# Queries loaded in runs of eight rows, and a tile's query stacks held together

### Which function is being tuned?

```python
# q, k, v: (2, 8, 768, 64); block 32, window 16
k_sum, v_sum = k.reshape(B, H, 24, 32, D).max(3), v.reshape(B, H, 24, 32, D).mean(3)
scores = concat([where(|i - j| < 16, q @ k.T / 8, -1e9), q @ k_sum.T / 8 + log(32)])
x = softmax(scores) @ concat([v, v_sum])          # (1536, 512)
expert = argmax(normalised(x) @ normalised(emb).T / tau)      # 8 experts
x = gate * (relu(x @ w1[expert]) @ w2[expert])    # 512 -> 1024 -> 512
h = x @ w_in                                      # 512 -> 2048
out = (P(h) / (Q(h) + 1e-6)) @ w_out              # P of degree 3, Q of degree 2
```

### Which lines change?

A query tile is loaded with partition (head, group of 8 rows) and 8 consecutive rows on each, in place of one row of every head on each partition. A transposed stack then holds 4 of the 8 rows of all heads, so both stacks are needed before a tile's first unit; `QS` holds two whole tiles, and the copies put every group of 4 rows at a stride of 8. TensorE transposes a tile's second stack at its preceding tile's first unit and the first stack a unit later. The second query split of GpSimd comes ahead of the first window. To make room `xT` has one buffer, and `mask` and `XT_second` move.

```diff
-        XT_second = Region(ra.at).take("XT_second", [P, 2, DM], F32R)
-        xT = ra.take("xT", [P, 2, KC, P], F32)
+        XT_second = Region(ra.at - 2 * H * D * 4).take("XT_second", [P, 2, DM], F32R)
+        xT = ra.take("xT", [P, KC, P], F32)
+        mask = ra.take("mask", [P, VARIANTS, KEYS + NSUM], F32)
...
-        QS = top_end.take("QS", [P, 2, 4, P], F32R)
+        QS = top_end.take("QS", [P, 2, H * P], F32R)
...
+        def qs_dst(v):
+            T, j = divmod(v, 2)
+            return QS[:, T % 2, :].rearrange("c (n r) -> c n r", r=RUN)[:, :, 4 * j:4 * j + 4]
+
+        def qs_src(j):
+            return bank[6 + j][:, :].rearrange("c (r n) -> c n r", r=4)
...
-                sp.dma_start(heads(qraw[:, T % 2, :]),
-                             q[b, :, t * P:(t + 1) * P, :].rearrange("h p d -> p h d")).then_inc(q_in[T % 2], 16)
+                sp.dma_start(qraw[:, T % 2, :],
+                             q[b, :, t * P:(t + 1) * P, :].rearrange("h (g r) d -> h g (r d)", r=RUN)).then_inc(q_in[T % 2], 16)
...
             split_q(0)
+            split_q(1)
             windows(0, 0)
             windows(0, 1)
-            split_q(1)
             windows(1, 0)
...
             def query_stack(v):
-                act.wait_ge(q_mm, v + 1)
-                if v >= 2:
-                    act.wait_ge(s_mm, 4 * v - 4)
-                A_.copy(pair(QS, v % 2), bank[6][:, :]).then_inc(qs_act, 1)
+                act.wait_ge(q_mm[0], v // 2 + 1)
+                if v >= 4:
+                    act.wait_ge(s_mm, H * (v // 2 - 1))
+                A_.copy(qs_dst(v), qs_src(0)).then_inc(qs_act, 1)
...
-                if T >= 2:
-                    act.wait_ge(lg_mm, T - 1)
+                if T >= 1:
+                    act.wait_ge(lg_mm, T)
...
-                V.tensor_copy(pair(QS, v % 2), bank[7][:, :]).then_inc(qs_dve, 1)
+                V.tensor_copy(qs_dst(v), qs_src(1)).then_inc(qs_dve, 1)
...
-                if u % 4 == 1 and 5 <= u and (u + 1) // 2 < STACKS:
-                    query_stack((u + 1) // 2)
+                if u % 4 == 1 and (u + 5) // 2 < STACKS:
+                    query_stack((u + 5) // 2)
...
-                wait_qs(pe, u // 2)
+                if p == 0:
+                    wait_qs(pe, 2 * T)
+                    wait_qs(pe, 2 * T + 1)
...
-                if u % 4 == 3 and (u + 3) // 2 < STACKS:
-                    query_stack((u + 3) // 2)
...
+                if u % 4 == 0 and (u + 6) // 2 < STACKS:
+                    query_stack((u + 6) // 2)
```

More of the change, by code:

```diff
@@ L52, in moe_mlp_kernel @@
     KB = KEYS - KA
+    RUN = 8
     PAIRS = H // 2
@@ L193, in moe_mlp_kernel @@
         es = top_end.take("es", [P, 3, 2 * KEYS], F32)
-        mask = top_end.take("mask", [P, VARIANTS, KEYS + NSUM], F32)
         assert top_end.at <= 229312
@@ L263, in moe_mlp_kernel @@
         kws_in = [[sem(f"kws_in{r}{half}") for half in range(2)] for r in range(2)]
-        q_mm, qs_act, qs_dve = sem("q_mm"), sem("qs_act"), sem("qs_dve")
+        q_mm = [sem("q_mm_even"), sem("q_mm_odd")]
+        qs_act, qs_dve = sem("qs_act"), sem("qs_dve")
         s_mm, s_read, exp_done = sem("s_mm"), sem("s_read"), sem("exp_done")
@@ L385, in halves_of @@
             return 2 * ch + 2 if ch < PER else f // (UF // CHUNKS // 2) + 1
-        def pair(t, s):
-            return t[:, s].rearrange("p a n -> p (a n)")
         block = ctx.enter_context(nc.Block())
@@ L574, in split_q @@
                 if T >= 2:
-                    pool.wait_ge(q_mm, 2 * (T - 1))
+                    pool.wait_ge(q_mm[0], T - 1)
+                    pool.wait_ge(q_mm[1], T - 1)
                 G_.tensor_copy(qhl[:, r, :, 0, :], heads(qraw[:, r, :])).then_inc(pool_chain, 1)
@@ L843, in x_columns @@
                 act.wait_ge(x_mm, T + 1)
-                if T >= 2:
-                    act.wait_ge(lg_mm, T - 1)
-                A_.copy(pair(xT, T % 2), bank[x_bank(T)][:, :]).then_inc(xt_done, 1)
+                if T >= 1:
+                    act.wait_ge(lg_mm, T)
+                A_.copy(xT[:, :, :].rearrange("p k n -> p (k n)"), bank[x_bank(T)][:, :]).then_inc(xt_done, 1)
             def square_sum(T):
@@ L1116, in query_stack @@
             def query_stack(v):
-                dve.wait_ge(q_mm, v + 1)
-                if v >= 2:
-                    dve.wait_ge(s_mm, 4 * v - 4)
-                V.tensor_copy(pair(QS, v % 2), bank[7][:, :]).then_inc(qs_dve, 1)
+                dve.wait_ge(q_mm[1], v // 2 + 1)
+                if v >= 4:
+                    dve.wait_ge(s_mm, H * (v // 2 - 1))
+                V.tensor_copy(qs_dst(v), qs_src(1)).then_inc(qs_dve, 1)
             def scored(u, i):
@@ L1533, in key_maxima @@
                 if g == 2:
-                    wait_qs(pe, 3)
+                    wait_qs(pe, 5)
                 transpose(bank[(6, 6, 7)[g]][:, g % 2 * P:(g % 2 + 1) * P], KMX[:, g, :, :].rearrange("p a d -> p (a d)").bitcast(F32))\
@@ L1539, in query_stack @@
                 T, j = divmod(v, 2)
-                if j == 0:
-                    pe.wait_ge(q_split, T + 1)
+                pe.wait_ge(q_split, T + 1)
                 if v >= 2:
@@ L1545, in query_stack @@
                     pe.wait_ge(xt_done, T - 2)
-                if v == 5:
+                if v == 7:
                     pe.wait_ge(ks_sb, KG)
-                if j == 1 and T >= 3:
-                    pe.wait_ge(lg_read, T - 2)
+                if j == 1 and T >= 4:
+                    pe.wait_ge(lg_read, T - 3)
                 for s in range(4):
@@ L1552, in query_stack @@
                                      qhl[:, T % 2, 4 * j + s, :, :].rearrange("p a d -> p (a d)").bitcast(F32))
-                last.then_inc(q_mm, 1)
+                last.then_inc(q_mm[j], 1)
             def keep_warm(b_, n):
@@ L1569, in scores @@
                     for keys in (KW, KWs):
-                        last = T_.matmul(bank[u % 2][:, i * 2 * P:i * 2 * P + KEYS], QS[:, u // 2 % 2, 2 * (u % 2) + i, :],
+                        last = T_.matmul(bank[u % 2][:, i * 2 * P:i * 2 * P + KEYS], QS[:, r, (2 * p + i) * P:(2 * p + i + 1) * P],
                                          keys[:, r, 2 * p + i, :], start=(keys is KW), stop=(keys is KWs))
@@ L1613, in logits @@
             def logits(T):
-                wait_qs(pe, min(2 * T + 5, STACKS - 1))
+                wait_qs(pe, min(2 * T + 7, STACKS - 1))
                 if T >= 1:
@@ L1618, in logits @@
                 for kc in range(KC):
-                    last = T_.matmul(bank[7][:, 0:E], xT[:, T % 2, kc, :], ET[:, kc, :],
+                    last = T_.matmul(bank[7][:, 0:E], xT[:, kc, :], ET[:, kc, :],
                                      start=(kc == 0), stop=(kc == KC - 1))
```

### What did one profiled run look like?

The page is one execution under the profiler, slowest core; times in us unless marked ns, Lnnn a source line. Parts: engine busy times, 40 slices in busy tenths (PEclk is TensorE's granted clock), DMA queues, the critical chain, the costliest instruction groups (busy, mean ns, idle before and its releaser), DMA issues.

```text
span 680.5 us, 11274 instructions
## 1 busy us (share of the span) xinstructions
PE 647.4 (95%) x3377; PEld 541.1 (80%) x3377; DVE 473.6 (70%) x944; ACT 405.9 (60%) x762; POOL 154.8 (23%) x198
## 2 busy tenths in 40 slices
PE   5997999979999999999999999999999999999997
PEld 5687899967777787888888888888888888888885
DVE  6875556737756973143234278999988899898886
ACT  6675667725565774244244277866676666766663
POOL 3669767616000022311102102001020000110000
PEclk9998989979999999999999999999999999999999
DMA  8878598648749994276106402001010000010001
GB/s 294 250 201 207 141 232 188 198 148 325 301 164 340 332 354 119 48 245 206 63 32 216 157 16 62 1 16 32 16 62 2 15 1 1 23 41 0 1 1 62
DMA packets 57226, 86.93 MB, mean 128 GB/s; under 512 B 32632, under 2 KB 32648, under 8 KB 56016
## 3 DMA queue, kind: packets, MB, share of 16 engines
q1 hardware_dynamic: 50272, 65.96, 31.4%
q0 software_dynamic: 6448, 20.22, 9.0%
q10 hardware_dynamic: 448, 0.02, 0.0%
HBM read 63.50 MB, written 13.74 MB: 114 GB/s over the span
## 4 chain that ended last, share of the span: by engine, by line
PE 70%; DMA 14%; ACT 3%; POOL 3%; DVE 3%; SPq 3%; issue 3%; DVEq 0%; ACTq 0%; POOLq 0%
PE bank L1782 20%; PE bank L1797 19%; PE bank L1745 10%; PE bank L1724 9%; DMA raw_late<-in_moe_w_dram 7%; PE bank L1496 6%; DMA KWs<-KW 3%; PE bank L1596 2%; ACT weights L881 2%; PE bank L1570 2%; DVE weights L1242 2%; DMA kraw<-in_k_dram 1%; PE bank L1598 1%; PE bank L1619 1%; SPq L422 1%
## 5 line engine op out<-in xcount | busy, mean ns | idle before, releaser
L1782 PE MATMUL bank<-X2T,weights 128*128 128x512 f32 x576 | 143.1, 397 | 0.0
L1797 PE MATMUL bank<-weights,G 128*128 128x512 f32 x576 | 139.3, 391 | 1.8 <-DVE G L1242 1.8
L1797 PEld LDWEIGHTS bank<-weights,G 128*128 128x128 f32 x576 | 108.0, 188 | 26.4 <-DVE G L1242 2.6
L1782 PEld LDWEIGHTS bank<-X2T,weights 128*128 128x128 f32 x576 | 107.7, 188 | 24.9
L1745 PE MATMUL bank<-weights,HT 128*128 (+1 forms) x456 | 111.2, 398 | 2.3 <-DVE HT L1242 2.3
L1724 PE MATMUL bank<-weights,XT 128*128 (+1 forms) x432 | 108.7, 400 | 4.4 <-DVE weights L1242 2.3
L1745 PEld LDWEIGHTS bank<-weights,HT 128*128 128x128 f32 x456 | 84.2, 188 | 22.0 <-issue 3.0
L1724 PEld LDWEIGHTS bank<-weights,XT 128*128 128x128 f32 x432 | 79.6, 188 | 24.2 <-issue 5.6
L933 ACT ACTIVATE qd<-bank,coef 128x512 f32<-128x512 f32 x48 | 33.1, 689 | 75.7 <-PE bank L1782 75.6
L1242 DVE TENSOR_TENSOR HT<-bank,HT 128x512 fp32r<-128x512 f32 x38 | 24.5, 686 | 65.4 <-ACT HT L961 64.4
L833 ACT ACTIVATE es<-es,nmx 128x182 f32<-128x182 f32 x96 | 42.6, 444 | 33.1 <-DVE nmx L1126 31.9
(11 more groups left out here) (239 smaller groups left out, 1097.3 us busy)
## 6 DMA issues: line engine op xcount, KB each, us to landing
raw_early<-in_moe_w_dram SPq DMA_DIRECT2D x14, 1024.0 KB, 6.7
raw_late<-in_moe_w_dram SPq DMA_DIRECT2D x14, 1024.0 KB, 9.1
KWs<-KW SPq DMA_DIRECT2D x48, 182.0 KB, 4.1
y_in_order<-yo POOLq DMA_DIRECT2D x19, 256.0 KB, 2.9
xg<-x_by_slot POOLq DMA_DIRECT2D x18, 256.0 KB, 5.6
x_all<-in_moe_w_dram SPq DMA_DIRECT2D x8, 512.0 KB, 5.1
qraw<-in_q_dram SPq DMA_DIRECT2D x12, 256.0 KB, 5.4
VA<-in_v_dram SPq DMA_DIRECT2D x20, 104.0 KB
```

Of the source, the lines that this page charges most:

```text
L1782: last = T_.matmul(bank[6 + f % 2][:, :], W[:, 0, wa, kc * F2 + f * P:kc * F2 + (f + 1) * P], X2T[c % 2][:, xa, kc * C_TOK:(kc + 1) * C_TO ...
L1797: last = T_.matmul(bank[tt][:, :], G[:, f % 2, ga, tt * P:(tt + 1) * P], W[:, 1, wa, f * DM:(f + 1) * DM], start=(f == 0 and n_ == 0), sto ...
```

### How fast was the old version?

| | |
|---|---|
| time, median of 3 runs | 680.83 us (680.09 to 691.26) |
| time of the profiled execution | 681.95 us, span 680.5 us |
| TensorE busy | 647.4 us (95%) |
| VectorE, ScalarE, GpSimd busy | 473.6, 405.9, 154.8 us |
| DMA queue of the sync engine | 50,272 packets, 65.96 MB |
| DMA packets under 512 B | 32,632 of 57,226 |
| chain that ended last | PE 70%, DMA 14%; of it the raw weights of the experts 7%, the key swaps 3% |

### What was predicted before the run?

Attention's matmul engine was taken as the limit only between stalls: idle 3.2 and 1.9 us plus lost clock about 2.3 and 1.1, 8.5 together, some 6 counted on; 681 less 6 is 675 us, range 668.5 to 681.5.

### What happened to the run time?

Change in run time: +1.3%.

The changed kernel took 690.45 us (median; 685.65 to 699.47), the kernel before in the same comparison 680.75 us. The ratio is 1.0127 with a 95% interval of 1.0084 to 1.0170: slower by about 8.6 us. The profiled execution took 692.32 us, its span 690.8 us.

A forecast was written before the change was run, and what follows sets the result against it.

The forecast's parts named there:

- The step that failed: Attention's query load: 128 pieces of 2 KB instead of 1,024 of 256 bytes, so it and the key swaps land sooner.
- the path: Attention: a 4.90 us query load holds GpSimd's queue, key windows behind it come late, and their swap takes 5.43 us.
- The hoped-for gain: Attention, 60 to 70 and 80 to 90 us: some 6 us saved of 8.5 us exposed idle and lost clock.
- the expert stages shift forward unchanged: Expert stages after the attention: they move earlier unchanged, so 681 less 6 is 675 us.
- The strongest way to the other side: Early attention tiles: tensor queue waits behind GpSimd's split, some 2 us and a clock drop in each of two; near 685 us.
- The point on the strided copies: Query copies on ScalarE and VectorE: 604 ns against 570, so 24 add about 1 us, on engines that wait.
- The wait for both stacks ahead of the first unit: Start of attention: second stack needed earlier and first unit waits for both, about half a microsecond, once.

### Why was the prediction wrong?

The change was forecast to save about 6 us, 675 us with a range to 681.5; it took 690.45 us, slower by 1.27% (0.84% to 1.70%).

**Main cause.** The new load has the 8 heads as the outermost dimension of its source, and each load ran on 8 of the 16 DMA engines: at most 11 of its pieces ran at once against 18 or 19 of other loads, and the DMA share was 0.50 where it ran nearly alone. With only the order of the same 2 KB pieces changed, 16 groups outermost in place of 8 heads, the kernel took 682.15 us against 682.39 for the kernel before (0.9967, 0.9923 to 1.0010): the loss was gone. With the old load put back and all else of the change kept, the ratio was 1.0008; with the new load alone put into the kernel before, it was 1.0135. (The kernels with an exchanged load attend with queries in permuted order; the work is the same, 3,377 matmuls in each.)

**The step that failed.** "I expect its load, and the swaps that share the DMA engines, to land sooner." It counted pieces, 128 in place of 1,024 at the same 256 KB, and took for granted that all engines carry them. They landed later: the 12 query loads took 6.4 us at the median against 5.4, the key swaps 4.6 against 4.1. An estimate from the trace's times of single pieces says why: 16 pieces of 2 KB on each of 8 engines need 16 x 84 ns = 1.34 us at least, and 64 pieces of 256 bytes on each of 16 need 64 x 18 ns = 1.15 us: no gain even on empty engines. On 16 engines it would be 8 x 84 ns = 0.67 us. Among other traffic the difference grows: the load of tile 3 took 4.90 us before, 6.22 in the changed kernel, and 3.91 with the groups outermost. Over all 12 loads even the groups outermost gave no gain, 5.4 us at the median as before; their swaps took 3.9.

**How it reached the end.** The forecast had the path right and its sign wrong. GpSimd's fixed queue waits for each query load and gathers the key windows behind it: its waits for queries rose from 25.9 to 37.9 us, of which some 8 us belong to the load (29.9 with the old load put back). The changed kernel fell behind in two steps. In the first, 4.8 us ahead of the first tile's logits, a small store of value means took 5.47 us (2.09 before), the sync queue held the next swap for it, and the tensor engine was idle 4.51 of the 10 us from 30 us on (1.09 before), with the granted clock at 0.83. With the groups outermost that store took 2.05 us, so it too follows the engines of the query load.

The second step, at the seventh tile, took the lag behind the kernel before from 6.7 us to 13.5; its cause stays open, and no run took it away by itself. There the sync queue took 2.17 us to issue a weight load (0.39 before), the key swap behind it landed 7.24 us after its issue, at 113.1 us (3.67 us for the same swap before), and the granted clock was 0.66 from 110 to 120 us. Not all of it need come from the 8 engines: in their single profiled executions both kernels with the groups outermost lose 3.4 us at the same tile, with a swap of 7.13 us in one, while the changed kernel with the old load loses nothing there. Some 4 us came back at the end, 2.4 of them where the wait for the last tile's values fell from 3.9 to 1.5 us.

**The hoped-for gain.** With all 16 engines the change measures 2.2 us less than before by its ratio (680.8 x 0.0033), with an interval from 5.2 less to 0.7 more. So the 6 us were also too many. The waits of the tensor engine for key swaps were still 4.4 us, against 5.8. And "the expert stages shift forward unchanged" did not hold in the profiled execution: the experts began at 152.0 us in place of 156.7, waited 3.0 us for gathered rows, which they had not done before, and by 178.6 us had 0.3 us of the 4.7 left. With the same load alone in the kernel before they began 6.9 us sooner and kept 5.1. Those are single executions, and no run isolates this.

**The strongest way to the other side** that was named, TensorE waiting for GpSimd's split because it asks for queries earlier, did not occur: with the old load and TensorE's new order the ratio was 1.0008. Its time (685 us) was nearer than the forecast's, by luck and not by its mechanism. The point on the strided copies held (570 ns before and after). The wait for both stacks ahead of the first unit came once, as said, but took 1.2 us against half a microsecond, with the old load and with the groups outermost alike; in the changed kernel itself the profile shows no such wait.

### What carries over to other kernels?

Before counting pieces, look at the outermost dimension of both sides of a DMA: with 8 there, half of the engines carried the load here, and exchanging the two outer dimensions gave the whole loss back. A load that a fixed queue waits for is worth its time to landing, not its number of pieces. A missing time to landing in the lines of issues, and a DMA share near 0.5 where one transfer runs alone, are the signs in the profile. The first stood in the profile before already, at the value loads of 104 and 54 rows; what they would gain was not tried. And whether a gain in one stage reaches the end depends on what the next stage waits for: in one profiled execution here, 4.7 us shrank to 0.3.

### What did the runs show of the hardware?

A piece of 2 KB took 84 ns at the median and one of 256 bytes 18 ns, so eight times the bytes cost 4.7 times the time. In traffic the 2 KB pieces of one load (tile 2, changed kernel) had a median of 148 ns. A load that ran on 8 engines updated its semaphore nine times, once ahead of its data, and one on 16 engines sixteen times. And the load on half of the engines delayed others: the 32 KB store of value means went from 2.09 to 5.47 us beside it, and back to 2.05 with the load on all 16.
